# Blocks four to seven of the large expert as two seven-product twins, small experts behind block eight

### Which function is being tuned?

```python
# x: [2304, 512]; w1: [8, 512, 1024]; w2: [8, 1024, 512]
logits = x @ w_gate + modality_bias[modality_id]
e_idx = np.argmax(logits, axis=1)
gate_w = softmax(logits)[arange(N), e_idx]
for e in range(8):
    mask = e_idx == e
    if mask.any():
        h = np.maximum(x[mask] @ w1[e], 0.0)
        out[mask] = gate_w[mask, None] * (h @ w2[e])
```

### What was edited?

Blocks four to seven (numbers 3 to 6) are computed as two twins of 512 tokens. Each twin's up product is a 2 x 2 block product (halves of the 512 inputs, halves of the 1024 hidden columns, two token blocks) made of seven block products and additions in place of eight block products. The four combinations of weight quarters are made once, by GpSimd from a second load of the weights, rounded by ScalarE and split by VectorE; the four combinations of activations are made for each twin. Intermediate results are copied from PSUM, added and then passed on. The down products stay. The small tiles move from behind the sixth to behind the eighth block, and their weights are loaded once the first down product of the second twin is done (`ly_ready` at 12). Combinations use buffers that the SoLU layer has left (w_hi, w_lo, work) and the buffers of the small experts' weights (entry0, entry1).

```diff
...
+        NK = KC // 2
+        comb_lo, comb_hi = w_lo[:, 0:KC * F], w_lo[:, KC * F:2 * KC * F]
+        comb_raw = entry1[:, 0:KC * F]
+        turn_hi = [w_hi[:, n * FF:n * FF + HALF] for n in range(4)]
+        turn_lo = [w_hi[:, n * FF + HALF:(n + 1) * FF] for n in range(4)]
+        turn_raw = [entry0[:, n * FF + HALF:(n + 1) * FF] for n in range(4)]
+        next_raw = [entry0[:, KC * F + n * FF + HALF:KC * F + (n + 1) * FF] for n in range(4)]
+        same_raw = [work[:, n * FF + HALF:(n + 1) * FF] for n in range(2)]
+        next_h_hi = [w_hi[:, KC * F + n * FF:KC * F + n * FF + HALF] for n in range(4)]
+        next_h_lo = [w_hi[:, KC * F + n * FF + HALF:KC * F + (n + 1) * FF] for n in range(4)]
...
-        ENTRIES_AT = 6
+        ENTRIES_AT = 8
+        FIRST_TWIN, TWINS = 3, 2
+        AFTER_TWINS = FIRST_TWIN + 2 * TWINS
+        assert AFTER_TWINS == ENTRIES_AT - 1 and ENTRIES_AT == BLOCKS - 1
...
-            with sp.Fori(NT - 3, NT) as t:
+            with sp.Fori(NT - 3, NT - 1) as t:
                 store(t)
+            for n in range(KC):
+                sp.dma_start(comb_raw[:, n * F:(n + 1) * F], rows1[:, n].rearrange("o p f -> (o p) f")).then_inc(w1_again, 16)
+            store(NT - 1)
+        def ups_before(o):
+            return 4 * (o if static(o) and o <= FIRST_TWIN else o - 2 * TWINS)
...
+        X_L, W_L, Y_L = ([x[:, q * HALF:(q + 1) * HALF] for q in range(2)] for x in (pair0, pair1, pair2))
+        COMB_AT = {"s1": (1, 1), "s2": (0, 0), "s3": (0, 1), "s4": (1, 0)}
+        COMB_ORDER = ("s1", "s3", "s2", "s4")
+        def quarter(x, kh, fh):
+            return x.rearrange("p (c f) -> p c f", c=KC)[:, kh * NK:(kh + 1) * NK, fh * HALF:(fh + 1) * HALF]
+        def comb(x, name):
+            return quarter(x, *COMB_AT[name])
+        def turned_x(xs, n):
+            return xs[n].rearrange("p (c n) -> p c n", c=NK)
+        def twin_x(o, half):
+            return lead_x_cols(o, half)[0]
+        def twin_pe(pe, k):
+            o = FIRST_TWIN + 2 * k
+            w11, w12, w22 = ((quarter(lead_hi[:, 0:KC * F], *at_), quarter(lead_lo[:, 0:KC * F], *at_))
+                             for at_ in ((0, 0), (1, 0), (1, 1)))
+            s1, s2, s3, s4 = ((comb(comb_hi, s), comb(comb_lo, s)) for s in ("s1", "s2", "s3", "s4"))
+            b11, b21 = (tuple(x[:, h * HALF:(h + 1) * HALF].rearrange("p (c n) -> p c n", c=NK) for x in (x_hi, x_lo))
+                        for h in range(2))
+            b22 = b11
+            t1, t2, t3, t4 = ((turned_x(turn_hi, n), turned_x(turn_lo, n)) for n in range(4))
+            def multiply(ps, w, x, first):
+                for j in range(4):
+                    n = 0
+                    for c in range(NK):
+                        for a, b in ((w[0], x[0]), (w[0], x[1]), (w[1], x[0])):
+                            n += 1
+                            ins = pe.matmul(ps[j // 2][:, j % 2 * BLK:(j % 2 + 1) * BLK], a[:, c, j * P:(j + 1) * P], b[:, c],
+                                            start=first and n == 1 and j % 2 == 0,
+                                            stop=n == 3 * NK, skip_group_check=True)
+                ins.then_inc(lprod, 1)
+            pe.wait_ge(lxl_ready, 2 * o + 1)
+            pe.wait_ge(lhl_ready, 4 * o)
+            multiply(X_L, w11, b11, True)
+            pe.wait_ge(comb_split, 1)
+            pe.wait_ge(turn_split, 4 * k + 1)
+            multiply(W_L, s1, t1, True)
+            pe.wait_ge(comb_split, 3)
+            pe.wait_ge(turn_split, 4 * k + 2)
+            pe.wait_ge(p1_kept, 2 * k + 2)
+            multiply(X_L, s2, t2, False)
+            pe.wait_ge(comb_split, 4)
+            pe.wait_ge(lxl_ready, 2 * o + 4)
+            pe.wait_ge(p5_kept_l, 2 * k + 2)
+            multiply(W_L, s4, b22, False)
+            pe.wait_ge(turn_split, 4 * k + 3)
+            pe.wait_ge(u2_kept, 2 * k + 2)
+            multiply(X_L, s3, t3, False)
+            if k == 0:
+                pe.wait_ge(place_link, 16)
+            multiply(Y_L, w12, b21, True)
+            pe.wait_ge(turn_split, 4 * k + 4)
+            pe.wait_ge(c22_added, 2 * k + 2)
+            multiply(X_L, w22, t4, False)
+            for tt in range(2):
+                lead_down(pe, o, tt, next_h_hi, next_h_lo)
+            for tt in range(2):
+                lead_down(pe, o + 1, tt)
...
+        def twin_act(act, k):
+            o = FIRST_TWIN + 2 * k
+            def relu(hi, src, q):
+                act.activation(hi[q], src[q], ACT.Relu).then_inc(lhh_ready, 1)
+            keep_product(act, same_raw, X_L, 1, k, p1_kept)
+            act.copy(x_hi[:, 0:HALF].rearrange("p (c n) -> p c n", c=NK), twin_x(o + 1, 1)).then_inc(lxh_ready, 2)
+            keep_product(act, next_raw[2:4], W_L, 2, k, p5_kept_l)
+            keep_product(act, next_raw[0:2], X_L, 3, k, u2_kept)
+            for q in range(2):
+                act.wait_ge(c12_added, 2 * k + q + 1)
+                relu(next_h_hi[0:2], next_raw[0:2], q)
+            for q in range(2):
+                act.wait_ge(c22_added, 2 * k + q + 1)
+                relu(next_h_hi[2:4], next_raw[2:4], q)
+            for q in range(2):
+                act.wait_ge(c11_added, 2 * k + q + 1)
+                relu(lead_h_hi[0:2], same_raw, q)
+            act.wait_ge(lprod, PRODUCTS * (k + 1))
+            for q in range(2):
+                relu(lead_h_hi[2:4], X_L, q)
+            lead_round_x(act, o + 2, 0)
+            lead_round_x(act, o + 2, 1)
+            if k < TWINS - 1:
+                for n in range(4):
+                    round_turn(act, k + 1, n)
+            for tt in range(2):
+                lead_take_y(act, o, tt, o + 1)
+            for tt in range(2):
+                lead_take_y(act, o + 1, tt, o)
...
+        def twin_dve(dve, k):
+            o = FIRST_TWIN + 2 * k
+            def add_up(raw, ps, n, kept, added):
+                dve.wait_ge(lprod, PRODUCTS * k + n)
+                for q in range(2):
+                    dve.wait_ge(kept, 2 * k + q + 1)
+                    dve.tensor_tensor(raw[q], ps[q], raw[q], ALU.add).then_inc(added, 1)
+            def rest(hi, lo, src, n):
+                for q in range(2):
+                    dve.wait_ge(lhh_ready, 4 * o + n + q + 1)
+                    dve.scalar_tensor_tensor(out=lo[q], in0=src[q], scalar=0.0, in1=hi[q].bitcast(F32),
+                                             op0=ALU.max, op1=ALU.subtract).then_inc(lhl_ready, 1)
+            dve.wait_ge(lxh_ready, 2 * o + 4)
+            dve.tensor_tensor(x_lo[:, 0:HALF].rearrange("p (c n) -> p c n", c=NK), twin_x(o + 1, 1),
+                              x_hi[:, 0:HALF].bitcast(F32).rearrange("p (c n) -> p c n", c=NK), ALU.subtract).then_inc(lxl_ready, 2)
+            add_up(next_raw[0:2], W_L, 4, u2_kept, c12_added)
+            add_up(next_raw[2:4], X_L, 5, p5_kept_l, c22_added)
+            rest(next_h_hi[0:2], next_h_lo[0:2], next_raw[0:2], 0)
+            rest(next_h_hi[2:4], next_h_lo[2:4], next_raw[2:4], 2)
+            add_up(same_raw, Y_L, 6, p1_kept, c11_added)
+            rest(lead_h_hi[0:2], lead_h_lo[0:2], same_raw, 4)
+            rest(lead_h_hi[2:4], lead_h_lo[2:4], X_L, 6)
+            lead_stage_scatter(dve, o, o + 1)
+            lead_rest_x(dve, o + 2, 0)
+            lead_rest_x(dve, o + 2, 1)
+            if k < TWINS - 1:
+                for n in range(4):
+                    rest_turn(dve, k + 1, n)
+            lead_stage_scatter(dve, o + 1, o)
...
+        def make_turns(pool, k):
+            o = FIRST_TWIN + 2 * k
+            b11, b21, b12, b22 = (twin_x(b, h) for b in (o, o + 1) for h in range(2))
+            t1, t2, t3, t4 = (turned_x(turn_raw, n) for n in range(4))
+            if k == 0:
+                pool.wait_ge(lead_split, 2 * PIECES)
+            else:
+                pool.wait_ge(lprod, PRODUCTS * k)
+            pool.tensor_tensor(t1, b12, b11, ALU.subtract).then_inc(turn_made, 1)
+            pool.wait_ge(turn_made, 4 * k + 1)
+            pool.tensor_tensor(t2, b22, t1, ALU.subtract).then_inc(turn_made, 1)
+            pool.tensor_tensor(t3, b22, b12, ALU.subtract).then_inc(turn_made, 1)
+            pool.wait_ge(turn_made, 4 * k + 3)
...
+            act.wait_ge(x2_ready, NT)
+            for n, name in enumerate(COMB_ORDER):
+                act.wait_ge(comb_made, n + 1)
+                act.copy(comb(comb_hi, name), comb(comb_raw, name)).then_inc(comb_rounded, 1)
...
+            lead_round_x(act, 2, 1)
+            for n in range(4):
+                round_turn(act, 0, n)
+            lead_take_y(act, 1, 0)
...
+            def rest_comb(n):
+                dve.wait_ge(comb_rounded, n + 1)
+                dve.wait_ge(comb_made, 4)
+                name = COMB_ORDER[n]
+                dve.tensor_tensor(comb(comb_lo, name), comb(comb_raw, name), comb(comb_hi, name).bitcast(F32),
+                                  ALU.subtract).then_inc(comb_split, 1)
...
             for n in range(4):
                 lead_rest_h(dve, 1, n)
...
```

(117 more changed lines are left out.)

### What does the profiler show before the change?

How to read it: one execution, slowest core, us unless ns; L and a number is a source line. 1 busy time by engine, 2 the same in 40 slices (tenths; PEclk the granted TensorE clock), 3 DMA queues, 4 the chain that set the end, 5 groups by cost and what they waited for, 6 DMA issues and landing times.

```text
span 590.9 us, 10793 instructions
## 1 busy us (share of the span) xinstructions
PE 570.3 (97%) x3513; PEld 466.7 (79%) x3514; DVE 324.6 (55%) x753; ACT 250.7 (42%) x762; POOL 230.4 (39%) x241
## 2 busy tenths in 40 slices
PE   5999999999999999999999999998999999999995
PEld 4777777777788878888888788997989974499894
DVE  5999999877668667876766623358112111130110
ACT  3888888746255454454444542211122121121120
POOL 5666666669666464354424360010010120101001
PEclk9999999999999999999999999999999999999998
DMA  9667777400000000040001400011950117200000
GB/s 181 163 164 174 175 174 193 87 21 19 18 19 19 18 19 36 19 146 33 36 19 43 155 19 12 21 37 39 408 191 0 50 36 255 93 8 33 15 17 35
DMA packets 68884, 47.31 MB, mean 80 GB/s; under 512 B 54745, under 2 KB 56761, under 8 KB 68849
## 3 DMA queue, kind: packets, MB, share of 16 engines
q1 hardware_dynamic: 64560, 40.49, 23.6%
q0 software_dynamic: 1920, 5.77, 2.7%
q10 hardware_dynamic: 2368, 0.59, 0.6%
HBM read 37.40 MB, written 9.96 MB: 80 GB/s over the span
## 4 chain that ended last, share of the span: by engine, by line
PE 89%; DVE 7%; issue 1%; ACT 1%; DMA 1%; POOL 0%; ACTq 0%; DVEq 0%; POOLq 0%
PE pair L1054 18%; PE bank L1070 16%; PE bank L634 15%; PE pair L634 14%; PE pair L786 5%; PE pair L814 3%; PE pair L1164 3%; PE pair L770 3%; PE pair L2067 2%; PE pair L2045 2%; PE pair L784 2%; PE bank L797 2%; PE bank L1184 1%; DVE arena L911 1%; DVE work L941 1%
## 5 line engine op out<-in xcount | busy, mean ns | idle before, releaser
L1126 POOL DMA_INDIRECT out<-work,lead_sidx x18 | 17.9, 992 | 173.0 <-ACT work L1110 156.5
L1054 PE MATMUL pair<-x_hi,lead_hi 128*128 128x256 f32 x288 | 82.1, 285 | 0.0
L1054 PE MATMUL pair<-x_lo,lead_hi 128*128 128x256 f32 x288 | 81.5, 283 | 0.0
L1054 PE MATMUL pair<-x_hi,lead_lo 128*128 128x256 f32 x288 | 81.5, 283 | 0.0
L634 PE MATMUL bank<-w_hi,lnT_hi 128*128 128x512 f32 x144 | 57.1, 397 | 0.0
L634 PE MATMUL bank<-w_hi,lnT_lo 128*128 128x512 f32 x144 | 56.2, 391 | 0.0
L1054 PEld LDWEIGHTS pair<-x_hi,lead_hi 128*128 128x128 f32 x288 | 55.2, 192 | 1.2 <-issue 0.8
L634 PE MATMUL bank<-w_lo,lnT_hi 128*128 128x512 f32 x144 | 56.1, 390 | 0.0
L1054 PEld LDWEIGHTS pair<-x_lo,lead_hi 128*128 128x128 f32 x288 | 55.3, 192 | 0.2
L1054 PEld LDWEIGHTS pair<-x_hi,lead_lo 128*128 128x128 f32 x288 | 55.3, 192 | 0.0
L1115 DVE SCALAR_TENSOR_TENSOR lead_h<-pair,lead_h 128x512 fp32r<-128x512 f32 x18 | 12.4, 691 | 74.9 <-ACT lead_h L1103 74.7
(11 more groups left out here) (279 smaller groups left out, 1380.8 us busy)
## 6 DMA issues: line engine op xcount, KB each, us to landing
entry<-in_moe_w SPq DMA_DIRECT2D x12, 1024.0 KB, 10.1
arena<-in_q SPq DMA_DIRECT2D x32, 144.0 KB, 2.8
x_dram<-work SPq DMA_DIRECT2D x18, 256.0 KB, 2.0
arena<-in_k SPq DMA_DIRECT2D x28, 144.0 KB, 3.1
arena<-in_v SPq DMA_DIRECT2D x16, 144.0 KB, 2.3
work<-in_v SPq DMA_DIRECT2D x16, 135.0 KB
arena<-in_moe_w_in SPq DMA_DIRECT2D x8, 256.0 KB, 3.2
arena<-in_moe_w_out SPq DMA_DIRECT2D x8, 256.0 KB, 3.7
```

What stands on the lines that cost most here:

```text
L1054: ins = pe.matmul(lead_h_ps[n % 2][:, jj * BLK:(jj + 1) * BLK], a[:, w], b[:, x], start=(passes == 1), stop=(passes == 3 * KC))
L1126: pool.indirect_dma_start(out=out, out_offset=bass.IndirectOffsetOnAxis(ap=lead_sidx[:, tt:tt + 1], axis=0), in_=lead_y[tt], in_offset=Non ...
```

### How fast was the old version?

| | before |
|---|---|
| median of 3 runs | 593.36 us (593.07 to 593.5) |
| profiled execution, its own time | 592.63 us |
| its span | 590.9 us |
| mean granted TensorE clock | 0.996 |
| busy: PE, weight loads, DVE, ACT, POOL | 97%, 79%, 55%, 42%, 39% |
| chain that ended last: PE, DVE, ACT, DMA | 89%, 7%, 1%, 1% |
| chain, TensorE in the lead's up product (L1054) | 18% |
| chain, TensorE in the lead's down product (L1070) | 16% |

### What was predicted before the run?

The prediction took TensorE to bound the kernel from the lead expert's first block to the end: 593.36 - 5.8 us for 48 dropped matmuls, plus a few tenths for dependencies inside the twins, gave 587.8 us, between 587.0 and 590.4.

### What happened to the run time?

Change in run time: -1.0%.

| | before | after |
|---|---|---|
| median | 593.34 us (593.07 to 593.5, 4 runs) | 587.08 us (586.61 to 587.43, 4 runs) |
| span of the profiled execution | 590.9 us | 584.9 us |
| ratio, 95% interval | | 0.9895 [0.9877, 0.9912] |

The account below looks back on a forecast made before the run.

Parts of the forecast that it names:

- 48 TensorE matmuls fewer: Lead expert's up products: two twins need 168 matmuls each where two blocks took 192; 48 x 0.12 = 5.8 us, all on the path.
- No wait inside a twin: In the twins: one product takes 2.9 us, a pair of operations on another engine about 1.3 us, so no wait expected.
- The few tenths allowed for dependencies: Inside the twins: a few tenths of a us added to the forecast time for dependencies.
- The preparation fits VectorE's gap: Before the third block's first rest: VectorE has 6.29 us idle; the added rests come to about 5.2 us.
- the slower outcome named in the forecast: VectorE's 5.2 us overflow its gap, weights late: 5 us tile-list delay plus 3 us weight wait, 595.6 us; slower given 0.05.
- GpSimd's part: Weight preparation: GpSimd makes four weight combinations in about 9.5 us, otherwise free after 350 us.
- The weights' margin: Before the first small tile: the 8 MB load, some 25 us, hides behind about 33.4 us of work, 8 us to spare.

### Why was the prediction right?

The forecast was 587.8 us (587.0 to 590.4), faster; the kernel took 587.08 us, close to the lower end of that range.

**The main cause: 48 TensorE matmuls fewer on a path that TensorE alone sets.** The forecast counted two twins of 168 up matmuls in place of four blocks of 96, at 0.12 us, 5.8 us. Measured, the two twins take 20.22 and 20.15 us in the chain, 40.37, where four blocks at 11.51 to 11.58 come to some 46.1, so 5.7 us less. Two runs show that it is the count. With one product in each twin done twice, 192 matmuls again and all else as changed, the twins took 23.10 and 23.03 us and the kernel 593.53 us, ratio to the kernel before 1.0012 [0.9997, 1.0028]; the order, the later weights and the straight code were all in place, and gave no gain. With only the order changed, the small tiles behind block eight, it took 593.03 us, 0.9995 [0.9985, 1.0004].

**No wait inside a twin.** The forecast argued that each intermediate has at least one product, 2.9 us, between making and reuse, against about 1.3 us for a pair of operations on another engine. TensorE's waits from 355 us on name no line of a twin; both that there are, 1.8 us for the tile list and 0.8 for issue, stood in the kernel before. The few tenths allowed for dependencies were not needed. The chain's gain in up products, 5.93 us, is the twins' 5.7 plus some 0.2 at the block behind the tiles (11.94 us before, 11.75 after), which the run with the order alone shows as well (11.77 us) without a change in its time. The time lies 0.7 us below the forecast: the unneeded tenths and this 0.2 are part of it, and the rest is no more than the medians of the kernel before differ by (593.36 us in the forecast, 593.11 over 25 runs).

**The preparation fits VectorE's gap, but barely.** Forecast: about 5.2 us of rests into 6.29 us of idle time. Measured: 4.85 us, 1.42 left before the third block's first rest. The slack was real but thin: with those six rests done twice the kernel took 591.98 us, 4.9 us more than the change, of which the chain puts 4.2 down to them. So the slower outcome named in the forecast, that the added work does not fit the gap, had a true mechanism; it wanted some 1.4 us more VectorE work than the change brings. Its path and price were off: it had the delay reach TensorE through the list of small tiles, 5 us for 5 us. In that run TensorE waited 2.5 us for the third block's first rest instead, its wait for the list stayed at 1.8 us, and a stretch at half the clock cost 1.76 us more.

**GpSimd's part.** The four weight combinations were priced at 9.5 us from 1024-column subtractions; they took 2.39 to 2.42 us each, from 350.53 to 360.4, before GpSimd's next task at 367. One VectorE subtraction of that size takes 1.22 us, two in a row 2.36. The Trainium skill, "GPSIMD Engine Reference", section "Elementwise — side-by-side cycle accounting", puts GpSimd at 1.96 times VectorE for a float32 `tensor_tensor`; the trace agrees, 2.40 us to 1.22.

**The weights' margin was mis-sized, twice.** The forecast had 33.4 us of other work over a load of 25 us, 8 us to spare. In the trace the down product that releases the load ends at about 489.9 us (479.01 + 10.9), the first issue starts at 492.82, 2.9 us later, and the last part lands at 520.4, 27.6 us after that, so 3.2 us is left before the first tile at 523.65. The other error goes the other way and is larger: the tile does not need all the weights at its start. With the load held back by one more down product, to 504.27 us, its last part landed at 531.0 us, 6.8 us after the first tile had started; the kernel took 587.14 us, and TensorE waited for nothing new. Neither error touched the time.

### What carries over to other kernels?

Where one engine sets a stage without gaps, price a change by the instructions it takes off that engine at their spacing in the chain; the added work elsewhere (here 17.4 us on VectorE, 13.9 on ScalarE, 22.2 on GpSimd) cost nothing here, because each piece ended before TensorE needed it; whether a piece does is read from the idle stretches that the timeline shows at that very place. Test the margin by doing the preparation twice, and confirm the cause by putting the dropped instructions back alone. A margin against a transfer is read per part, from when each part's first matmul comes.

### What did the runs show of the hardware?

**A wait of 2.5 us can cost 4.3.** In the profiled execution of the kernel with VectorE's preparation doubled TensorE waited 2.5 us and went on at full speed; about 1.1 us later the granted clock fell to 0.50 (1.2 GHz) for some 3.3 us, with TensorE fully busy, and then rose again. Matmuls of 256 columns came every 0.21 us in place of 0.12, and that cost 1.76 us. The wait of 1.8 us in the same stage shows no such fall in the kernels before and after (granted clock 1.00 from 408 to 417 us), and in the other five traces the granted clock is 1.00 from 20 to 580 us. That the wait brought the fall on is read from this one trace. The Trainium skill, "TensorE: Matmul & The Clock Gate", section "What's actually happening", says that the clock has two levels only; the rows agree, 0.50 and 1.00.

**GpSimd and VectorE slow each other.** Behind the first twin two rests of 512 columns took 2.37 us on VectorE while GpSimd made the third and fourth activation combinations for the next twin, and these took 1.81 and 1.62 us. Behind the second twin, with GpSimd idle, the same two rests took 1.29 us, and the combinations for the first twin, made with no such rest beside them, 1.30. (Rests x_lo behind the first and the second twin; combinations for the second and for the first twin; then a small VectorE instruction behind the first and the second twin.)

```profile
440.11 2.37 DVE L1129 TENSOR_TENSOR x_lo<-xT,x_hi 128x512 fp32r<-128x512 f32 x2
480.95 1.29 DVE L1129 TENSOR_TENSOR x_lo<-xT,x_hi 128x512 fp32r<-128x512 f32 x2
...
438.87 1.30 POOL L1323 TENSOR_TENSOR entry<-xT,entry 128x512 f32<-128x512 f32 x1
440.11 1.81 POOL L1324 TENSOR_TENSOR entry<-xT 128x512 f32<-128x512 f32 x1
442.01 1.62 POOL L1326 TENSOR_TENSOR entry<-xT,entry 128x512 f32<-128x512 f32 x1
...
373.09 1.30 POOL L1324 TENSOR_TENSOR entry<-xT 128x512 f32<-128x512 f32 x1
...
438.94 1.25 DVE L1159 TENSOR_SCALAR lead_sidx<-lead_rows 128x2 int32<-128x2 f32 x1
480.88 0.16 DVE L1159 TENSOR_SCALAR lead_sidx<-lead_rows 128x2 int32<-128x2 f32 x1
```

The Trainium skill, "SBUF — State Buffer", section "Who interferes with whom", says that a VectorE instruction with two SBUF inputs contends with a GpSimd instruction that reads SBUF. The trace agrees. The small instruction of 128x2 elements shows more: it took 1.25 us in place of 0.16 and ended at 440.19 us, as GpSimd's second combination did (440.17). None of this cost time here, with TensorE busy in the down products.
